# Attention on one core: K's low part on GpSimd, the widest copy on ScalarE, row sums from a ones column, and another order of work in a step

**Profiler page.** The page is one execution under the profiler, slowest core; times in us unless marked ns, Lnnn a source line. Parts: engine busy times, 40 slices in busy tenths (PEclk is TensorE's granted clock), DMA queues, the critical chain, the costliest instruction groups (busy, mean ns, idle before and its releaser), DMA issues.

```text
span 2091.3 us, 33809 instructions
## 1 busy us (share of the span) xinstructions
PE 2045.7 (98%) x11708; PEld 1856.3 (89%) x11708; DVE 1466.1 (70%) x2795; ACT 877.1 (42%) x1874; POOL 714.9 (34%) x613
## 2 busy tenths in 40 slices
PE   7999989999999999999999999999999999999997
PEld 6888879999999989988988998998998998899896
DVE  7887789776768777656676666666667665665663
ACT  6666655554543333333343433433334333333341
POOL 3343341111242423433442432442444342343242
PEclk9999999999999999999999999999999999999999
DMA  7534238677341221221231221221222222122120
GB/s 250 183 112 135 98 109 278 218 225 241 122 142 51 81 62 60 81 71 53 80 107 55 72 81 61 61 81 61 61 81 91 61 81 70 52 81 76 57 69 31
DMA packets 115337, 211.31 MB, mean 101 GB/s; under 512 B 20976, under 2 KB 20976, under 8 KB 115184
## 3 DMA queue, kind: packets, MB, share of 16 engines
q1 hardware_dynamic: 108496, 187.68, 28.7%
q0 software_dynamic: 6400, 20.98, 2.9%
q10 hardware_dynamic: 288, 0.66, 0.1%
HBM read 188.29 MB, written 20.97 MB: 100 GB/s over the span
## 4 chain that ended last, share of the span: by engine, by line
PE 88%; DVE 6%; issue 3%; ACT 0%; POOL 0%; DMA 0%; DVEq 0%; SPq 0%; ACTq 0%; POOLq 0%
PE b_pso L1787 12%; PE b_pso L1789 12%; PE b_pso L1788 12%; PE b_psp L1733 11%; PE b_psp L1736 11%; PE b_psp L1735 11%; PE a_pso L605 2%; PE b_psp L1142 2%; PE b_psp L1144 2%; PE b_psp L1143 2%; PE b_pso L1142 2%; PE b_pso L1144 2%; PE b_pso L1143 2%; DVE a_sc L866 1%; DVE a_pt L875 1%
## 5 line engine op out<-in xcount | busy, mean ns | idle before, releaser
L1554 POOL TENSOR_TENSOR b_w2l<-b_w2r,b_w2h 128x512 fp32r<-128x512 f32 x184 | 232.1, 1295 | 878.2 <-ACT b_w2h L1972 878.2
L1733 PE MATMUL b_psp<-b_x,b_ah 128*128 128x384 f32 x1344 | 450.5, 335 | 0.0
L1787 PE MATMUL b_pso<-b_w2h,b_hh 128*128 128x512 f32 x1152 | 449.6, 390 | 0.4 <-DVE b_acc L2415 0.4
L1736 PE MATMUL b_psp<-b_x,b_al 128*128 128x384 f32 x1344 | 449.8, 335 | 0.0
L1735 PE MATMUL b_psp<-b_x,b_ah 128*128 128x384 f32 x1344 | 449.4, 334 | 0.0
L1789 PE MATMUL b_pso<-b_w2h,b_hl 128*128 128x512 f32 x1152 | 449.4, 390 | 0.0
L1788 PE MATMUL b_pso<-b_w2l,b_hh 128*128 128x512 f32 x1152 | 449.2, 390 | 0.0
L2415 DVE SCALAR_TENSOR_TENSOR b_acc<-b_pso,b_prob,b_acc 128x512 f32<-128x512 f32 x252 | 189.0, 750 | 262.5 <-PE b_pso L1789 255.2
L2008 ACT ACTIVATE b_p1u<-b_psp 128x384 f32<-128x384 f32 x96 | 46.5, 484 | 574.9 <-PE b_psp L1736 574.9
L1789 PEld LDWEIGHTS b_pso<-b_w2h,b_hl 128*128 128x128 f32 x1152 | 216.2, 188 | 45.2
L1733 PEld LDWEIGHTS b_psp<-b_x,b_ah 128*128 128x128 f32 x1344 | 252.3, 188 | 4.2
(11 more groups left out here) (358 smaller groups left out, 3611.0 us busy)
## 6 DMA issues: line engine op xcount, KB each, us to landing
dense_raw<-in_moe_w SPq DMA_DIRECT2D x192, 256.0 KB, 3.7
b_w2r<-in_moe_w SPq DMA_DIRECT2D x192, 256.0 KB, 2.9
weights_raw<-in_moe_w SPq DMA_DIRECT2D x176, 256.0 KB, 4.0
weights_raw<-in_q SPq DMA_DIRECT2D x30, 320.0 KB, 4.4
weights_raw<-in_k SPq DMA_DIRECT2D x32, 288.0 KB, 4.0
y_sorted<-dense_raw SPq DMA_DIRECT2D x11, 512.0 KB, 4.6
y_sorted<-r_y POOLq DMA_DIRECT2D x22, 256.0 KB, 3.9
weights_raw<-in_p SPq DMA_DIRECT2D x16, 320.0 KB, 4.0
```

Of the source, the lines that this page charges most:

```text
L1554: g_.tensor_tensor(w2l[:, j, :], w2r[:, j, :], w2h[:, j, :].bitcast(F32), ALU.subtract).then_inc(s_wl, 1)
L1733: t_.matmul(bank, ah[:, i, d, col], bh[i][:, d, :], start=(first and d == 0), stop=False, skip_group_check=True)
L1736: m = t_.matmul(bank, al[:, i, d, col], bh[i][:, d, :], start=False, stop=(d == CH - 1), skip_group_check=True)
L1787: t_.matmul(o, hh[:, f, tok], w2h[:, f, :], start=(q == 0), stop=False)
```

**Starting point.**

| what | before |
|---|---|
| time, median of 3 (lowest to highest) | 2092.32 us (2091.93 to 2093.16) |
| the profiled execution, its own time | 2093.01 us |
| its span | 2091.3 us |
| busy PE, PEld (weight load) | 98%, 89% |
| busy DVE, ACT, POOL | 70%, 42%, 34% |

**Computes.**

```python
def _attn_ref(q, k, v, M_prev, z_prev, beta):       # B, H, S, D = 4, 8, 576, 64
    scores = np.where(causal, -1000000000.0, scale * np.matmul(q, k.transpose(0, 1, 3, 2)))
    scores = scores - scores.max(-1, keepdims=True)
    a = np.exp(scores)
    a /= a.sum(-1, keepdims=True) + 1e-09
    local = np.matmul(a, v)
    # phi(x) = max(x, 0) or exp(x) - 1, plus 1
    mem_out = (phi(q) @ M_prev) / (phi(q) . z_prev + 1e-6)
    g = 1.0 / (1.0 + np.exp(-beta))
    return g * mem_out + (1 - g) * local

def reference(**kwargs):
    x = attention output as 2304 x 512 tokens
    x = _moe_ref(x, ...)      # one of 8 experts per token
    return _moe2_ref(x, ...)  # 8 experts on every token, weighted
```

**Patch.**

- The subtraction that makes K's low part moves from VectorE to GpSimd, behind relu(q) and the combination of each head.
- The copy of the widest transposed probabilities (step 3 of a head, 512 columns) moves from VectorE to ScalarE, with a semaphore of its own; the other four copies stay on VectorE.
- V has a column of ones behind each 64 columns, so that the output matmul also gives the row sum. exp has no accumulated output any more, the matmul with V is 65 columns wide (130 in step 3) where it was 96 (128 and 64 in steps 3 and 4), and V is loaded in pieces of 256 bytes where it was one piece of 2,560 bytes for each partition.
- In a step TensorE transposes the probabilities of step s - 2 ahead of the scores of step s, and VectorE copies ahead of taking the maximum.

```diff
--- before.py
+++ after.py
@@ -169,9 +169,9 @@
     PH = H // 2
     MW = D + 1
     FT = 2 * GT
-    VW = 96
-
-    FREE, FOUND = NI * D + 32, 480
+    VW = MW
+
+    FREE, FOUND = 352, 480
 
     with ExitStack() as ctx:
         def sb(name, shape, dt=F32):
@@ -182,7 +182,7 @@
 
 
         flat = c["weights_raw"][:].rearrange("p c w -> p (c w)")
-        nq, nk, nv = 2 * WS, 2 * S, NI * 2 * D + 32
+        nq, nk, nv = 2 * WS, 2 * S, NI * 2 * MW
         rawq = flat[:, 0:2 * nq].rearrange("p (j t w) -> p j t w", j=2, t=2)
         rawk = flat[:, 2 * nq:2 * nq + 2 * nk].rearrange("p (j t w) -> p j t w", j=2, t=2)
         rawp = flat[:, 2 * (nq + nk):2 * (nq + nk) + 2 * WS].rearrange("p (j w) -> p j w", j=2)
@@ -200,9 +200,8 @@
         prob = sb("prob", [P, NI, WS])
         nmax = sb("nmax", [P, NI])
         pt = sb("pt", [P, 2, 512])
-        redl = sb("redl", [P, 4, NI, D])
+        redl = sb("redl", [P, 4, NI, MW])
         redm = sb("redm", [P, 2, NI, 2, MW])
-        rsum = sb("rsum", [P, 4, NI])
         den = sb("den", [P, 2, NI, 2])
         rden = sb("rden", [P, 2, NI, 2])
         wt = sb("wt", [P, 2, NI, 2])
@@ -298,6 +297,7 @@
         s_p = sem("probs")
         s_pt = sem("probs_t")
         s_ptc = sem("pt_ready")
+        s_pta = sem("widest_pt_ready")
         s_o = sem("out_psum")
         s_red = sem("red_ready")
         s_den = sem("den_chain")
@@ -358,6 +358,15 @@
 
             eng.dma_start(rawk[:, m % 2, t], k[m, :, t, :]).then_inc(s_qk_in[m % 2][t], 16)
 
+        def copied(eng, t):
+
+            if t < 0:
+                return
+            if t % NI == NI - 2:
+                eng.wait_ge(s_pta, t // NI + 1)
+            else:
+                eng.wait_ge(s_ptc, t + 1 - (t + 2) // NI)
+
         def slot(m):
 
             return (m + 2) % 3
@@ -370,7 +379,8 @@
             def load_values(m):
 
                 j = slot(m)
-                sp.dma_start(rawv[:, j, 0:NI * 2 * D], v[m]).then_inc(s_v_in[j], 16)
+                sp.dma_start(rawv[:, j].rearrange("p (a w) -> p a w", w=MW)[:, :, 0:D],
+                             v[m].rearrange("p (a d) -> p a d", d=D)).then_inc(s_v_in[j], 16)
                 for t in range(2):
                     rows = slice(t * D, (t + 1) * D)
                     sp.dma_start(mz[rows, j, t, 0:D], Mf[bass.ds(m * 2 * D + t * D, D), :]).then_inc(s_v_in[j], 16)
@@ -479,10 +489,15 @@
                 after(pool, s_m, 5 * (m - 1))
                 g.tensor_scalar(phi[:, m % 2], rawp[:, m % 2], 0.0, None, ALU.max).then_inc(s_relu, 1)
 
+            def k_low(m, t):
+
+                pool.wait_ge(s_hi, 4 * (m - 1) + 2 * t + 1)
+                g.tensor_tensor(kl[:, m % 2, t], rawk[:, m % 2, t], kh[:, m % 2, t].bitcast(F32), ALU.subtract).then_inc(s_kl, 1)
+
             def combine(n, b, h):
 
                 par = h % 2
-                local = redl[:, h % 4]
+                local = redl[:, h % 4, :, 0:D]
                 memory = redm[:, h // 2 % 2, :, h % 2, 0:D]
                 dst = xs[:, b * NI:b * NI + NI, h * D:(h + 1) * D] if isinstance(b, int) else \
                     xs[:, bass.ds(b * NI, NI), h * D:(h + 1) * D]
@@ -521,8 +536,10 @@
                                 combine(b * H + h, b, h)
                             else:
                                 combine(b * H + h, b - 1, H + h)
-                        if t == 0 and exists(b, last, mm + 1, PH):
-                            relu(b * PH + mm + 1)
+                        if exists(b, last, mm + 1, PH):
+                            if t == 0:
+                                relu(b * PH + mm + 1)
+                            k_low(b * PH + mm + 1, t)
                     if last and mm == 2:
                         first_marks()
 
@@ -584,7 +601,7 @@
                 par, rows = (h * NI + i) % 2, (TAIL if i == NI - 1 else P)
 
                 pe.wait_ge(s_p, t + 1)
-                after(pe, s_ptc, t - 1)
+                copied(pe, t - 2)
 
                 pe.sem_inc(s_passed, 1)
                 for j in range(i + 1):
@@ -596,13 +613,13 @@
 
                 par, rows = (h * NI + i) % 2, (TAIL if i == NI - 1 else P)
 
-                pe.wait_ge(s_ptc, t + 1)
+                copied(pe, t)
                 if i == 0:
                     after(pe, s_red, n)
-                width = (VW, VW, VW, 2 * D, D)[i]
+                width = 2 * MW if i == NI - 2 else MW
                 for j in range(i + 1):
-                    at = (2 * j + h % 2) * D
-                    mm_ = t_.matmul(pso[0:rows, i * D:i * D + width], pt[:, par, j * rows:(j + 1) * rows],
+                    at = (2 * j + h % 2) * MW
+                    mm_ = t_.matmul(pso[0:rows, i * MW:i * MW + width], pt[:, par, j * rows:(j + 1) * rows],
                                     rawv[:, slot(n // 2), at:at + width], start=(j == 0), stop=(j == i),
                                     skip_group_check=True)
                 mm_.then_inc(s_o, 1)
@@ -612,7 +629,7 @@
 
                 t = (b - 1) * NI + X_TURNS[s]
                 pe.wait_ge(s_x, b * H)
-                pe.wait_ge(s_ptc, b * len(steps) + s - 2)
+                copied(pe, b * len(steps) + s - 3)
                 for cc in range(DC):
                     mm_ = t_.transpose(pst[:, (s + 1) % 2, cc * P:(cc + 1) * P], xs[:, t, cc * P:(cc + 1) * P], ident[:])
                 mm_.then_inc(s_gt, 1)
@@ -664,11 +681,17 @@
             def body(b, last):
                 T = len(steps)
                 for s, (h, i) in enumerate(steps):
+                    if b == 0 and s == 2:
+                        pe.wait_ge(s_const, 1)
+                    if b and s - 1 in X_TURNS:
+                        pe.wait_ge(s_gc, (b - 1) * NI + X_TURNS[s - 1] + 1)
+                    if last and s in (19, 24, 34):
+                        pe.wait_ge(s_ro, (19, 24, 34).index(s) + 1)
+                    if exists(b, last, s - 2, T):
+                        turn(b * T + s - 2, *steps[s - 2])
                     scores(b, h, i)
                     if s % 2:
                         memory(b, h // 2, s % 10 // 2)
-                    if b == 0 and s == 2:
-                        pe.wait_ge(s_const, 1)
                     if b and s - 1 in X_TURNS:
                         x_logits(b, X_TURNS[s - 1])
                     if b and s in X_TURNS:
@@ -677,13 +700,6 @@
                         first_ranks()
                     if last and s == 32:
                         first_sources()
-                    if last and s in (19, 24, 34):
-                        pe.wait_ge(s_ro, (19, 24, 34).index(s) + 1)
-                    if b and s - 1 in X_TURNS:
-                        pe.wait_ge(s_gc, (b - 1) * NI + X_TURNS[s - 1] + 1)
-                    if exists(b, last, s - 2, T):
-                        turn(b * T + s - 2, *steps[s - 2])
-
                     for back_by in (4, 3):
                         if (back_by == 4) == (steps[s - back_by][1] == 0) and exists(b, last, s - back_by, T):
                             output(b * T + s - back_by, *steps[s - back_by], b * H + (steps[s - back_by][0] if s >= back_by else -1))
@@ -734,17 +750,23 @@
 
                 act.wait_ge(s_max, 5 * n + i + 1)
                 after(act, s_pt, 5 * n + i - 4)
-                if i == 0:
-                    after(act, s_wt, n - 3)
-                a_.activation(prob[:, i, 0:w], sc[:, i, 0:w], ACT.Exp, bias=nmax[:, i:i + 1], scale=-1.0,
-                              accum_out=rsum[:, h % 4, i:i + 1]).then_inc(s_p, 1)
+                a_.activation(prob[:, i, 0:w], sc[:, i, 0:w], ACT.Exp, bias=nmax[:, i:i + 1],
+                              scale=-1.0).then_inc(s_p, 1)
+
+            def widest_turned(t):
+                par = t % 2
+
+                act.wait_ge(s_pt, t + 1)
+                after(act, s_o, t - 1)
+                a_.activation(pt[:, par, 0:(NI - 1) * P], pst[:, par, 0:(NI - 1) * P], ACT.Copy).then_inc(s_pta, 1)
 
             def copy_out(t, h, n):
 
 
                 act.wait_ge(s_o, t + 1)
                 after(act, s_x, n - 3)
-                a_.activation(redl[:, h % 4], pso[:, 0:NI * D].rearrange("p (i d) -> p i d", d=D),
+                after(act, s_wt, n - 3)
+                a_.activation(redl[:, h % 4], pso[:, 0:NI * MW].rearrange("p (i d) -> p i d", d=MW),
                               ACT.Copy).then_inc(s_red, 1)
 
             for t in range(2):
@@ -771,6 +793,8 @@
                         x_copy(b, s)
                     if last and s >= 38:
                         last_copied(s - 38)
+                    if steps[s - 2][1] == NI - 2 and exists(b, last, s - 2, T):
+                        widest_turned(b * T + s - 2)
                     softmax(b, h, i)
                     if last and s in (35, 36, 37, 38):
                         c["later"]["first_weights_hi"](act, s - 35)
@@ -797,6 +821,7 @@
                 a_.activation(turned_x(b, j), pst[:, (s + 1) % 2], ACT.Copy).then_inc(s_gc, 1)
 
             batches(body)
+            widest_turned(NH * NI - 2)
```

(18 more changed lines are left out.)

**Effect.** The edit cost 1.4% of the run time.

The changed kernel takes 2120.68 us (median of 4 runs, 2117.99 to 2124.86) against 2092.74 us: 27.9 us slower, ratio 1.0136, 95% interval 1.0124 to 1.0147. Its profiled execution took 2117.99 us, with a span of 2116.4 us.

What follows compares the result with a forecast made beforehand. In attention VectorE was taken to set the pace together with TensorE. Of some 45 us removed from VectorE, 0.45 x 45 = 20 us were to return from 2092.74 us, giving 2073 us, 8 times in 10 between 2056 and 2089 us.

Steps and rivals of the forecast that it cites:

- the scores now wait for exp of two steps before: In attention, transposition ahead of the scores: this wait expected mostly hidden, with VectorE and ScalarE lighter; no size given.
- the place of K's low part on GpSimd: In attention: subtraction estimated at 1.46 us on GpSimd, off the path because GpSimd has 5.6 us free a head.
- the 20 us that a lighter VectorE was to give back: In attention: VectorE loses some 45 us over about 31 heads; it ends the wait in 45%, so 20 us return.
- the strongest way to a slower time: Attention's loop of scores, maximum, exp, transposition costs 0.9 us a head beyond VectorE's relief, 30 us: 2122 us; slower had 0.10.
- V in pieces of 256 bytes: At the kernel's start: loading V in these pieces may delay the first loads by a microsecond or two.

**Why the prediction was wrong.**

**The main cause.** The order of work in a step makes the kernel slower: with the old order put back alone, the changed kernel falls from 2120.7 to 2096.6 us, 24.1 of the 27.9 us that the change cost. With K's low part back on VectorE as well, the same swap is worth 22.6 us (2113.4 to 2090.8). The prediction, 2073 us, had said of this order: the scores now wait for exp of two steps before, and that will be mostly hidden because VectorE and ScalarE are lighter. This is the step that failed. Two more terms were wrong: the place of K's low part on GpSimd, put at nothing, costs 5.7 to 7.3 us, and the 20 us that a lighter VectorE was to give back did not come.

The order decides over how many steps the engines depend on themselves. In the old order the chain is maximum of step s, exp, transposition, copy, and then, behind the copy on VectorE, the maximum of step s + 3: a trip round it has three steps of time. In the new order the transposition of step s comes ahead of the scores of step s + 2, and its copy ahead of the maximum of step s + 2: the same trip has two. The chain of waits of the kernel with the new order and K's low part on VectorE shows such a trip (start, us, what):

```profile
135.10 0.28 DVE a_pt L895
135.38 0.46 DVE a_sc L884
135.88 0.62 ACT a_prob L746
136.51 0.14 issue
136.64 0.52 PE a_pst L601 x3
```

Copy, maximum, exp, transposition, with nothing between them but hand-overs: 2.06 us at one of the narrower shapes. Two steps last about 3.2 us in the middle of a batch (16.0 us for two heads, ten steps, before). So a trip fits while nothing else is in it, but what VectorE also does for a pair of heads (Q's low part, phi, the normalisers) stands in the same queue, and whichever comes ahead of the copy or the maximum makes the trip longer than two steps. Then TensorE stands still. With K's low part on VectorE, where the place of that subtraction plays no part, two heads inside a batch take 16.8 us with the new order and 15.9 with the old one; the turns from one batch to the next, where TensorE also transposes finished outputs and multiplies them for the choice of experts, take 28.9, 29.4 and 23.5 us for two heads against 22.1 to 22.2. (At the two longest TensorE is granted its lower clock for 13.7 us each, of which more below.)

How much room was left can be read off the profiled executions: the time from the end of exp to the start of its transposition, median over steps 10 to 119 of attention (before, reading the sum behind exp takes 0.19 us of it). Every row below the first is the changed kernel with what is named put back.

| kernel | room, us | starts within 0.2 us of exp's end | time, us |
|---|---|---|---|
| the kernel before | 1.21 | 0% | 2092.7 |
| old order and K's low part on VectorE | 1.21 | 0% | 2090.8 |
| old order | 1.10 | 0% | 2096.6 |
| old order on TensorE only | 0.74 | 16% | 2112.8 |
| old order on VectorE only | 0.49 | 34% | 2112.4 |
| nothing: the changed kernel | 0.19 | 56% | 2120.7 |
| K's low part on VectorE, new order | 0.19 | 51% | 2113.4 |
| widest copy on VectorE, new order | 0.18 | 58% | 2116.3 |

The shortest hand-over from exp to the transposition is 0.14 us. With the whole old order TensorE always came more than 0.2 us after exp, so it did not wait for it; in the changed kernel the transposition starts right behind exp in more than half of the steps. By the code both halves close a two-step loop by themselves (through the copy, or through the scores), which fits that putting back only one returns 8 us of 24. That the order costs its 22.6 to 24.1 us is shown. That it does so through the distance, three steps or two, is the reading that the waits, the room and the two halves fit; no run lengthened the distance with the new order kept.

**K's low part on GpSimd was priced right and placed wrong.** The prediction had it at 1.46 us and off the path, since GpSimd has time; it takes 1.41 us. But put back alone it returned 7.3 us, and 5.7 us in the kernel with the old order. Here is one place in the changed kernel (start, us, engine, instruction, and the idle time ahead of it):

```profile
72.72 1.43 POOL L495 TENSOR_TENSOR a_kl<-weights_raw,a_kh 128x576 fp32r<-128x576 f32 x1
...
72.93 1.89 DVE L856 TENSOR_TENSOR a_qs<-weights_raw,a_qs 64x640 fp32r<-64x640 f32 x1
...
76.32 0.42 DVE L897 COPY a_pt<-a_pst 128x256 f32<-128x256 f32 x1
76.66 0.68 DVE L886 CUSTOM_DVE_ANT_0 a_sc<-a_pss,a_mask 128x512 f32<-128x512 f32 x1
...
76.80 0.66 PE L622 MATMUL a_pso<-weights_raw,a_pt 128*128 128x65 f32 x4 [1.67 <-DVE a_pt L897]
...
77.39 0.72 ACT L753 ACTIVATE a_prob<-a_sc,a_nmax 128x512 f32<-128x512 f32 x1 [3.51 <-DVE a_nmax L886]
...
78.25 1.09 PE L608 MATMUL a_pst<-ident,a_prob 128*128 128x128 f32 x4 [0.79 <-ACT a_prob L753]
```

Q's low part, 0.82 us undisturbed, takes 1.89 us because GpSimd's subtraction began 0.21 us earlier. Then 1.4 us of small work follows that only this step has, so the copy and the maximum come late: TensorE waits 1.67 us, ScalarE 3.51 us and TensorE again 0.79 us. At 150.72 us, with the same stretch (1.90 us) and without the small work, the three waits are 0.21, 2.17 and 0.92 us. Of the 22.5 us that VectorE was to hand to GpSimd (30 times 0.75), 17.8 us come back as stretching: 10 times of Q's low part, 8 times of the sum that begins a head's normaliser. The Trainium skill says of this, in "SBUF — State Buffer", section "Who interferes with whom", that a VectorE instruction with two inputs in SBUF, or in a two-port mode, and a GpSimd instruction that reads SBUF exclude each other, the later one waiting for the whole of the earlier. The trace agrees: 1.89 us is the 0.82 us and nearly all of the 1.22 us that GpSimd still had to run. Whether the sum of the normaliser, which has one input, runs in such a mode is not shown here; it is held as long, 1.22 us where 0.16 is undisturbed.

**The relief of VectorE was not worth what its share of the chain said.** The prediction took VectorE's 6% of the chain that ended last, 125 us, as 45% of attention, and so 20 us back of 45 removed. None of it came. In the changed kernel VectorE is busy for 28.96 us in four heads inside a batch, as before (28.82), though 5.8 us of its work were taken away there: 4.3 us came back as holding by GpSimd, and the rest does not show in its busy time. With only the widest copy taken from VectorE, and the ones column, it is busy for 27.69 us, and the kernel runs at 2090.8 us, ratio 0.9997 (0.9988 to 1.0007): nothing won for 0.28 us a head. VectorE then waits for scores 25.1 us from 40 to 260 us, where it had waited 12.7 us. A share of the chain says who came last, not how far behind the next one is. TensorE is close behind: by its modelled ends it is busy for 29.97 of the 31.96 us of those four heads before, and for 30.48 of 31.86 with the relief. What else holds the old order at 16.0 us for two heads these runs do not settle.

**The clock adds to it, and is not the cause.** TensorE was granted 1.2 GHz instead of 2.4 for 27.3 us of attention in the changed kernel, 6.8 us in the kernel before, each time behind a lull of TensorE such as the one above: its transposition at 78.25 us takes 1.09 us for four where four took 0.63 us at the full clock. The longest such stretch follows a wait of 1.51 us of TensorE for a copy on ScalarE, which ends at 247.4 us (busy time of each engine and granted clock, the second fence with the same columns):

```profile
core 0: us, PE busy (x) PEld busy (x) DVE busy (x) ACT busy (x) POOL busy (x), PEclk, DMA share, GB/s
240.00:250.00 10.00, 7.85 (x63) 7.03 (x62) 7.33 (x17) 4.61 (x10) 3.27 (x3) 0.94 0.71 235
```
```profile
250.00:260.00 10.00, 10.00 (x51) 9.74 (x50) 2.32 (x10) 3.26 (x7) 4.04 (x4) 0.50 0.11 44
```

At the two turns of a batch ahead of this one in the changed kernel, the first head, from one output copy to the next, took 12.4 and 13.1 us; here it took 18.3 us, 12.5 of them at the low clock: about 5.5 us lost, 0.44 us for each. At that rate the 20.5 us more at the low clock cost some 9 us, an estimate; by the four runs of the changed kernel (2117.99 us at a mean granted clock of 0.992, 2124.86 us at 0.987, so some 21 us more at the low clock) it is 0.3 us for each, or some 7 us. That the kernel is slower without it too is shown by the changed kernel with TensorE's old order: its profiled execution has a mean granted clock of 0.997, as good as the 0.996 before, and a span of 2107.0 us, 15.7 us longer.

**What held.** The prediction named as the strongest way to a slower time a loop of scores, maximum, exp and transposition costing 0.9 us a head, 2122 us in all; 2120.7 us was measured. The loop is there, but that the number agrees is in part luck: the order makes up 22.6 to 24.1 us of the loss, the place of K's low part another 5.7 to 7.3, which that sum did not have, and VectorE's relief, which the loop was to outweigh, did not come. The prediction gave this 0.10, because it counted VectorE's load and did not count over how many steps the loop closes. V in pieces of 256 bytes, feared for a microsecond or two at the start, cost nothing that shows: with them, the old order and K's low part on VectorE, the copy of the first head's output ends at 22.1 us, against 22.2 us before.

**What to carry to other kernels.**

Before moving work inside a software pipeline, follow one item round all engines and count over how many steps it returns to the same queue; then compare the time of one trip, with the longest other instruction that can stand in it, to that many steps. An engine with free time is no free place for work if it shares access to memory with the engine that is to be relieved. And read how far behind the second comer is before giving a price to relief: here 0.69 us a head was taken from VectorE, its busy time fell by 0.28 us a head, and the kernel won nothing. To see whether an engine got lighter, compare its busy time over the same work, not over the same time.

**What was not expected of the hardware.**

A VectorE instruction on 128 x 5 elements, 0.16 us undisturbed, took up to 1.24 us while GpSimd subtracted; 8 of 32 were held. How often this happens depends on how the two queues fall: in the kernel before, with GpSimd's own work there too, only 1 of 32 was held, and in the changed kernel with TensorE's old order 11 were, up to 1.45 us. Moving work back does not free it either: K's low part on VectorE, 0.75 us each time before, took up to 1.37 us in the changed kernel with it and the old order put back, held by another GpSimd instruction that it had not met before.
